# Attention and angle stage taken batch by batch, with token-mixing products placed between the attention steps of the second batch

### What is the reference?

```python
# attention: B, H, S, D = 2, 8, 768, 64; block, window = 32, 16
k_sum = k.reshape(B, H, nb, block, D).max(axis=3)
v_sum = v.reshape(B, H, nb, block, D).mean(axis=3)
scores_l = scale * q @ k^T, kept where |i - j| < window
scores_s = scale * q @ k_sum^T + log(block)
x = softmax([scores_l, scores_s]) @ [v, v_sum]      # then (B, S, 512)

# second layer
theta = x @ w_theta
zr, zi = x * cos(theta), x * sin(theta)
y = einsum('ts,bsd->btd', w_tok_r, zr) + einsum('ts,bsd->btd', w_tok_i, zi)
u = x + y
x = u + maximum(u @ w_ch, 0)

# third layer: d_ff = 1024
u, v = split(gelu_tanh(x @ w_in))
v_s = einsum('ts,bsd->btd', w_sg, layer_norm(v) * g_ln) + b_sg
out = x + (u * v_s) @ w_out
```

### What was edited?

Pairs are taken batch by batch: pairs 0 to 3 are batch 0, pairs 4 to 7 batch 1. After pair 3 the angle stage of batch 0 runs, with four of the eight pieces of w_tok_r split in it. Then attention of batch 1 runs. TensorE takes the real-part products of batch 0 there: products 0 and 1 token by token at the start, products 2 to 4 in two pieces each between the steps of pairs 4 to 6, product 5 around pair 7, product 6 behind it. The angle stage of batch 1 follows, then product 7, and products 8 to 15 (batch 1). The other four pieces of w_tok_r are split during pairs 4 and 5. For batch 1 both halves of a pair use the same two score banks, and the mixing products of batch 0 use banks 0 and 1. The split of w_tok_i begins after product 8 instead of after product 0. The buffers are laid out anew. Core of the diff:

```diff
+        def scores(i, h, g):
+
+            return ps[:, (4 if h == 0 or i >= B0 else 0) + g, :]
...
+        def mix_bank(g):
+
+            return ps[:, g % 2 if g < 8 else 4 + g % KD, 0:CH]
...
+            next_k(7)
+            for n in range(2):
+                load_w(w_tokr, n, J_WR + n, n, 576)
+            sp.wait_ge(pv_done, 8)
+            load_v(5)
+            for n in range(2, 6):
                 load_w(w_tokr, n, J_WR + n, n % 2, 576)
+            sp.wait_ge(scores_done, 10)
+            load_q(6)
+            for n in range(6, JOBS_WR):
+                load_w(w_tokr, n, J_WR + n, n % 2, 576)
+            sp.wait_ge(pv_done, 10)
+            load_v(6)
+            sp.wait_ge(scores_done, 12)
+            load_q(7)
+            sp.wait_ge(pv_done, 12)
+            load_v(7)
...
+            for i in range(B0, PAIRS):
+                if i < PAIRS - 2:
+                    spread_key_max(i + 2)
+                    tree(i + 2)
+                if i < PAIRS - 1:
+                    spread_vmean(i + 1)
+                for n in range(2 * i - 4, min(2 * i - 2, JOBS_WR)):
+                    lo("wr", n, J_WR + n, n % 2)
+            angle_stage(1, 0)
...
+            for b in range(B):
+                act.preload_act_table(ACT.Exp)
+                attention(b)
+                act.preload_act_table(ACT.Sin)
+                angle_stage(b)
...
+            last_pair(B0 - 1)
+            angle_stage(0, JOBS_WR // 2, {})
+
+            masked(B0, 0)
+            add_mixed(0)
+            add_mixed(1)
+            masked(B0, 1)
+            for i in range(B0, PAIRS):
+                if i < PAIRS - 2:
+                    key_max(i + 2)
+                if i < PAIRS - 1:
+                    masked(i + 1, 0)
+                if i < PAIRS - 2:
+                    windows(i + 2)
+                if i > B0:
+                    divide(i - 1, 0, 2)
+                    normalise(i - 1, 0)
+                if i < PAIRS - 1:
+                    masked(i + 1, 1)
+                if i > B0:
+                    normalise(i - 1, 1)
+                for n in range(2 * i - 4, min(2 * i - 2, JOBS_WR)):
+                    hi("wr", n, J_WR + n, n % 2, (J_WR + n) // 2)
+                add_mixed(i - 2)
+            last_pair(PAIRS - 1)
+            angle_stage(1, 0, {0: 6, 6: 7})
+
+            dve.wait_ge(resid_done, NT)
+            for g in range(8, 32):
+                add_mixed(g)
+                if g == 8:
 
                     dve.wait_ge(zi_done, NT)
                     dve.wait_ge(zrl_done, NT)
-                if g < JOBS_WI:
-                    hi("wi", g, J_WI + g, g % 2, (J_WI + g) // 2)
+                if g < 8 + JOBS_WI:
+                    n = g - 8
+                    hi("wi", n, J_WI + n, n % 2, (J_WI + n) // 2)
...
+            def mix(g, j0, j1):
+
+                part, b, h, k = g // 16, g // 8 % 2, g // KD % 2, g % KD
                 wh, wl = ((wrh, wrl), (wih, wil))[part]
                 half, source = ((HALF_R, CH), (CH, S))[part]
-                for k in range(KD):
-                    g = h * KD + (part * 16 + b * 8 + k)
-                    if not (isinstance(g, int) and g < 4):
+                if j0 == 0:
+                    if part == 0:
+                        pe.wait_ge(w_lo, J_WR + JOBS_WR // 2 * (h + 1) if b == 0 else J_WI)
+                    if 2 <= g < 8:
+                        pe.wait_ge(mix_used, g - 1)
+                    elif g >= 12:
                         pe.wait_ge(mix_used, g - 3)
-                    if isinstance(g, int) and g in (2, 3):
-                        pe.wait_ge(zr_done, NT - 3 + g)
-                    z0 = b * TPB * DM + k * P
-                    products(ps[:, 4 + k, 0:CH],
-                             [(zh[:, z0 + j * DM:z0 + j * DM + P], zl[:, z0 + j * DM:z0 + j * DM + P],
-                               wh[:, ds(h * half + j * source, CH)], wl[:, ds(h * half + j * source, CH)])
-                              for j in range(TPB)]).then_inc(mix_done, 1)
-
-            for part in range(2):
-                for b in range(B):
-                    if part == 0:
-                        pe.wait_ge(w_lo, J_WI)
-                        pe.wait_ge(zrl_done, (b + 1) * TPB)
-                    else:
-                        pe.wait_ge(w_lo, J_CH)
-                        pe.wait_ge(zil_done, (b + 1) * TPB)
-                    if (part, b) == (0, 0):
-                        mix(part, b, 0)
-                        mix(part, b, 1)
-                    else:
-                        with pe.Fori(0, 2) as h:
-                            mix(part, b, h)
-
+                    elif g >= 10:
+                        pe.wait_ge(zr_done, NT - 11 + g)
+                last = products(mix_bank(g),
+                                [(zh[b][:, j * DM + k * P:j * DM + k * P + P],
+                                  zl[b][:, j * DM + k * P:j * DM + k * P + P],
+                                  wh[:, h * half + j * source:h * half + j * source + CH],
+                                  wl[:, h * half + j * source:h * half + j * source + CH])
+                                 for j in range(j0, j1)], j0 == 0, j1 == TPB)
+                if j1 == TPB:
+                    last.then_inc(mix_done, 1)
+
+            def mix_by_token(g):
+
+                for j in range(TPB):
+                    pe.wait_ge(zrl_done, g // 8 * TPB + j + 1)
+                    mix(g, j, j + 1)
+                    mix(g + 1, j, j + 1)
+
+
+            pe.wait_ge(warm_set, 1)
+            for n in range(WARM):
+                pe.matmul(ps[:, 7, :], x_nat[:, 0:P], x_nat[:, 0:DM], start=True, stop=True)
+            query_key(0, 0)
+            pe.wait_ge(ident_in, 16)
+            query_key(0, 1)
+            for i in range(B0 - 1):
+                for h in range(2):
+                    query_key(i + 1, h)
+                    turn(i, h)
+
+                    if h == 1:
+                        weigh(i, 0)
+                    elif i:
+                        weigh(i - 1, 1)
+            weigh(B0 - 2, 1)
+            turn(B0 - 1, 0)
+            turn(B0 - 1, 1)
+            weigh(B0 - 1, 0)
+            weigh(B0 - 1, 1)
+
+            turn_x(0)
+            turn_x(1)
+            pe.wait_ge(w_lo, JOBS_ATT)
+            for t in range(TPB):
+                angle(t)
+
+            query_key(B0, 0)
+            mix_by_token(0)
+            query_key(B0, 1)
+            for i in range(B0, PAIRS - 1):
+                for h in range(2):
+                    query_key(i + 1, h)
+                    mix(i - 2, HALF * h, HALF * (h + 1))
+                    turn(i, h)
+                    if h == 1:
+                        weigh(i, 0)
+                    elif i > B0:
+                        weigh(i - 1, 1)
+            weigh(PAIRS - 2, 1)
+            mix(5, 0, HALF)
+            turn(PAIRS - 1, 0)
+            mix(5, HALF, TPB)
+            turn(PAIRS - 1, 1)
+            weigh(PAIRS - 1, 0)
+            weigh(PAIRS - 1, 1)
+            mix(6, 0, TPB)
+            turn_x(TPB)
+            turn_x(TPB + 1)
+            for t in range(TPB, NT):
+                angle(t)
+            mix(7, 0, TPB)
+            pe.wait_ge(resid_done, NT)
+            mix_by_token(8)
+            for g in range(10, 16):
+                mix(g, 0, TPB)
+            for b in range(B):
+                pe.wait_ge(w_lo, J_CH)
+                pe.wait_ge(zil_done, (b + 1) * TPB)
+                for g in range(16 + 8 * b, 24 + 8 * b):
+                    mix(g, 0, TPB)
...
-        return a.reshape((B, H // 2, 2) + a.shape[2:]).swapaxes(0, 1).reshape((PAIRS, 2) + a.shape[2:])
+        return a.reshape((PAIRS, 2) + a.shape[2:])
```

More of the change, by code:

```diff
@@ L50 @@
 PAIRS = B * H // 2
+B0 = PAIRS // B
 HALF = 3
@@ L126, in build @@
-        pt = [[at(f"pt{h}{g}", 166144 + 3072 * h + 1536 * g, GROUP * P) for g in range(2)]
-              for h in range(2)]
[L128 to L133, removed]
+        turns = [at(f"turns{s}", 192512 + 2048 * s, DM) for s in range(2)]
@@ new lines, in build @@
+        qs = [at(f"qs{s}", 48128 + 6144 * s, S) for s in range(2)]
+        vt = [at(f"vt{s}", 60416 + 6144 * s, S) for s in range(2)]
+        ks = [at(f"ks{s}", 143360 + 5760 * s, QTILES * COLS) for s in range(2)]
+        vs = [at(f"vs{s}", 154880 + 6240 * s, QTILES * 2 * DV) for s in range(2)]
+        kt = [at(f"kt{s}", 167360 + 3200 * s, KPAD) for s in range(2)]
+        vtree = [at(f"vtree{n}", 173760 + o, c) for n, (o, c) in
+                 enumerate([(0, 384), (1536, 192), (2304, 96), (2688, 48)])]
@@ new lines, in build @@
+        vsum = [at(f"vsum{s}", 176640 + 96 * s, NBLK) for s in range(2)]
+        vmean = [at(f"vmean{s}", 176832 + 544 * s, 2 * DV) for s in range(2)]
+        mask = at("mask", 177920, 3 * COLS)
+        negmax = [at(f"negmax{s}", 179360 + 64 * s, QTILES) for s in range(2)]
+        den = at("den", 179488, QTILES)
+        rden = at("rden", 179552, QTILES)
```

(255 more changed lines are left out.)

258 lines of the change are left out of this document (86 added, 172 removed).

### What did one profiled run look like?

How to read it: one execution, slowest core, us unless ns; L and a number is a source line. 1 busy time by engine, 2 the same in 40 slices (tenths; PEclk the granted TensorE clock), 3 DMA queues, 4 the chain that set the end, 5 groups by cost and what they waited for, 6 DMA issues and landing times.

```text
span 394.5 us, 6806 instructions
## 1 busy us (share of the span) xinstructions
PE 368.1 (93%) x2606; PEld 325.4 (82%) x2606; DVE 188.7 (48%) x461; ACT 136.9 (35%) x274; POOL 204.1 (52%) x168
## 2 busy tenths in 40 slices
PE   7497867988899999999999999999999999999996
PEld 3376646876699999999998888888888999998885
DVE  2799867799954411222113752420237646234222
ACT  1399958487980110300011112321236501111000
POOL 2789852498987760542445757752008387332100
PEclk9579989999999999999999999999999999999999
DMA  8979954233102300011001111232000010000222
GB/s 259 343 215 330 259 121 115 82 91 112 40 2 80 108 27 0 0 52 57 0 0 54 55 53 61 59 96 80 0 0 2 0 37 18 0 0 28 106 80 106
DMA packets 13307, 30.85 MB, mean 78 GB/s; under 512 B 1632, under 2 KB 2912, under 8 KB 13280
## 3 DMA queue, kind: packets, MB, share of 16 engines
q1 hardware_dynamic: 13280, 30.48, 25.7%
HBM read 27.33 MB, written 3.15 MB: 77 GB/s over the span
## 4 chain that ended last, share of the span: by engine, by line
PE 79%; DVE 11%; DMA 5%; issue 2%; POOL 1%; SPq 1%; ACT 1%; DVEq 0%; POOLq 0%
PE ps L906 75%; DMA vs<-v_win 3%; DMA vt<-v_t 2%; DVE probs L714 2%; PE ps L962 2%; DVE turns L801 1%; DVE wrh L674 1%; DVE xth L746 1%; DVE xtl L748 1%; DVE zr L814 1%; PE ps L943 1%; PE ps L925 1%; DVE x_nat L736 1%; POOL vtree L450 1%; SPq L343 1%
## 5 line engine op out<-in xcount | busy, mean ns | idle before, releaser
L825 DVE TENSOR_TENSOR resid<-resid,ps 128x384 f32<-128x384 f32 x32 | 17.7, 552 | 60.5 <-PE ps L906 60.5
L559 ACT ACTIVATE probs<-probs,negmax 128x120 f32<-128x120 f32 x96 | 30.2, 390 | 14.4 <-DVE negmax L714 14.4
L539 POOL TENSOR_TENSOR vnl<-vraw,vnh x12 | 16.9, 1444 | 34.2 <-ACT vnh L661 34.2
L906 PE MATMUL ps<-wrh,zl 128*128 128x384 f32 (+1 forms) x96 | 32.1, 334 | 0.0
L906 PE MATMUL ps<-wsh,vnl 128*128 128x384 f32 (+1 forms) x96 | 32.1, 334 | 0.0
L906 PE MATMUL ps<-wrh,zh 128*128 128x384 f32 (+1 forms) x96 | 32.1, 334 | 0.0
L906 PE MATMUL ps<-wsh,vnh 128*128 128x384 f32 (+1 forms) x96 | 32.1, 334 | 0.0
L906 PE MATMUL ps<-wrl,zh 128*128 128x384 f32 (+1 forms) x96 | 32.1, 334 | 0.0
L906 PE MATMUL ps<-wsl,vnh 128*128 128x384 f32 (+1 forms) x96 | 32.1, 334 | 0.0
L906 PE MATMUL ps<-wih,zh 128*128 x96 | 32.1, 334 | 0.0
L906 PE MATMUL ps<-wil,zh 128*128 x96 | 32.1, 334 | 0.0
(11 more groups left out here) (118 smaller groups left out, 1036.8 us busy)
## 6 DMA issues: line engine op xcount, KB each, us to landing
vs<-v_win SPq DMA_DIRECT2D x8, 585.0 KB, 7.6
kt<-k_t SPq DMA_DIRECT2D x8, 400.0 KB, 6.5
qs<-q_t SPq DMA_DIRECT2D x8, 384.0 KB, 6.2
vt<-v_t SPq DMA_DIRECT2D x8, 384.0 KB, 6.6
out<-resid SPq DMA_DIRECT2D x12, 256.0 KB, 2.0
raw<-w_tokr SPq DMA_DIRECT2D x8, 288.0 KB, 2.8
raw<-w_toki SPq DMA_DIRECT2D x6, 384.0 KB, 3.1
raw<-w_sg SPq DMA_DIRECT2D x8, 288.0 KB, 2.9
```

The source lines that it names most:

```text
L539: pool.tensor_tensor(rows(vnl[b], j, DM), rows(vraw[b], j, DM), rows(vnh[b], j, DM).bitcast(F32), ALU.subtract).then_inc(vnl_done, 1)
L559: last = act.activation(p, p, ACT.Exp, bias=negmax[s][:, j:j + 1], scale=-1.0)
L825: dve.tensor_tensor(resid_tile(k, c), resid_tile(k, c), ps[:, 4 + k, 0:CH], ALU.add).then_inc(mix_used, 1)
L906: last = pe.matmul(dst, a, b, start=n == 0, stop=n == len(every) - 1)
```

### What were the times without the change?

| | us |
|---|---|
| time, median of 3 runs | 394.66 (392.34 to 397.05) |
| the profiled execution: its own time | 396.28 |
| the profiled execution: span | 394.5 |
| TensorE busy (share of the span) | 368.1 (93%) |
| VectorE busy | 188.7 (48%) |
| ScalarE busy | 136.9 (35%) |
| GpSimd busy | 204.1 (52%) |
| addition of a mixing product into resid, VectorE, mean of one | 0.552 |
| masked scores, VectorE, mean of one 128x120 tile | 0.271 |

### Faster or slower?

New time over old: 1.057, so slower.

The changed kernel takes 417.75 us (median of 4 runs, 416.29 to 419.69); the kernel before, on the same chip, takes 395.83 us. The ratio is 1.057 (95% interval 1.048 to 1.066): the change is slower by 21.9 us. The profiled executions differ by 22.4 us in span (416.9 against 394.5).

What follows compares the result with a forecast made beforehand. The prediction took TensorE as the scarce engine, with only its idle time able to change. From 394.7 us it took off 5 (filled pairs) and 2 (angles), added 5 and 1 (passages) and 7 (stall): about 401 us, range 390 to 411.

Steps and rivals of the forecast that it cites:

- TensorE's work stays the same, so only its idle time can change: Premise for attention, angle stage and mixing: TensorE, the scarce engine, keeps its work; only its waiting can shrink or grow.
- the stall before the imaginary part: In the mixing: w_tok_i pieces and GpSimd's low parts take about 25 us against 18 us of products; TensorE stands 7 us.
- the first passage: From batch 0's angles to batch 1's attention: last tile's tail, then VectorE's additions and masked scores, a loss of 5 us.
- the second: The second passage between stages, whose place the prediction did not spell out: a loss of 1 us.
- the gain in the angle stage: In batch 1's angle stage: VectorE no longer has the split of w_tok_r there, a gain of 2 us.
- filling four pairs wins about 5 us: In batch 1's attention: mixing products fill TensorE's idle time, some 1.2 us in each of four pairs, a gain of 5 us.

### Why was the prediction right and wrong?

It forecast slower, 401 us, and the kernel took 417.75. The direction was right. Three steps failed: a cost of about 8 us was not in the sum, the attention, which was to gain 5 us, lost 4.2 even without that cost, and the premise that only idle time can change was wrong.

**Main cause, not in the sum: the weights of the angle stage, about 8 of the 21.9 us.** The reordered kernel needs all eight pieces of w_theta after four pairs, so it loads and splits two to a pair, through two raw buffers, in the same in-order queue as q, k and v. The load of a piece waits until GpSimd has split the piece before last (the queue stood 23.0 us for this, 7.8 before); the loads of the next pair wait behind it; ScalarE waits for the piece (12.5 us) ahead of the next exponentials, and TensorE for those (up to 7.8 us at once). The prediction priced the passages between stages and never asked what the first stage has to finish sooner. This cause was shown from both sides. The kernel before with two pieces to a pair, and nothing else of the change, took 404.14 us, 7.9 us slower than without. In the changed kernel a buffer for each piece, loaded one step earlier, moved the first angle product from 53.2 to 45.4 us; it was worth 3.7 us alone (414.01 us, with executions that overlap those of the changed kernel), where a piece of w_tok_r was then late, and 7.1 us (411.93 to 404.82) once the second stall below was gone.

**Wrong: "TensorE's work stays the same, so only its idle time can change".** Its instructions stayed the same, 2606, but its busy time rose from 368.1 to 378.6 us. Behind waits of 1.8 to 7.8 us the granted clock was half (1.2 of 2.4 GHz): matmuls of the mixing started 0.32 us apart behind the 4.9 us wait, 0.17 ahead of it, and 0.18 again from 184.8 us on. The Trainium skill, page "TensorE: Matmul & The Clock Gate", section "Part 1: The HAM clock gate", says that the throttled clock is the default and that activity releases it; the trace agrees, with these spacings. A wait thus cost its own length and slower products behind it: without the 4.9 us wait the kernel was 5.8 us faster (6.2 in the span of the profiled execution).

**Right, and nearly to size: the stall before the imaginary part.** Predicted was that only eight products separate the first addition from the imaginary part, and that GpSimd would make TensorE stand 7 us. It stood 4.9 us, with 1.6 us more for the slow products. When VectorE made the six low parts of z instead, the time fell by 5.8 us, to 411.93. From the first addition to the sixth low part it was 24.0 us (25 estimated), and the products left took 19.1 (18 estimated).

**Right in size: the first passage,** from batch 0's angles to batch 1's attention. 5 us were estimated, for the tail of the last tile and for VectorE's additions and masks; 5.3 us were measured. In the trace TensorE stood 2.2 us there for GpSimd's low parts of the last tiles and 1.4 us for VectorE's masks, and the half clock behind the first of these waits cost an estimated 1.4 us more (some ten matmuls 0.32 instead of 0.17 us apart); the prediction had not asked about the clock and priced the additions, which TensorE did not wait for, so the size is in part luck. **Too low: the second,** read as the one from the last angle to the mixing: 1 us against about 2.1 (7.0 without the 4.9 us wait).

**Too low: the gain in the angle stage.** 2 us were estimated, for the splits of w_tok_r that leave VectorE in batch 1's tiles; the last six tiles took 19.3 us and had taken 24.0, the first six 19.4 in both kernels. The mechanism fits, and TensorE's waits for VectorE's angles fell from 3.8 to 1.0 us.

**Wrong in effect: "filling four pairs wins about 5 us".** The products placed between the steps hide more than that against the same order without them: with products 2 to 5 taken behind the attention the kernel took 428.55 us, 10.8 us more. But the attention that they fill is not the attention of before. Without its products it took 80.5 us against 67.5, and still 71.7 us with both stalls removed: 4.2 us lost where 5 were to be won. The rest of its loss, 8.8 us, went with the stalls. The trace shows that attention starts and drains twice now, and that its second half waits for q of the last pair behind pieces of w_tok_r (3.1 us with both stalls removed) with slower products behind that wait. Which of these makes the 4.2 us, or whether it is that both halves of a pair now share two score banks, no run shows; this cause stays open.

With both stalls removed (a buffer for each piece of w_theta, and the six low parts on VectorE) the kernel took 404.82 us, 8.9 over the kernel before. The traces, whose spans differ by 7.9, put that down to the first passage (6.3 us), attention (4.2) and the second passage (2.2), less the 4.7 us of the angle stage; no run took the passages away, so this part is read from the trace and not shown by an experiment. Loading q of pair 7 ahead of w_tok_r moved that wait to w_tok_r and gained nothing (405.87 us).

### What carries over to other kernels?

When a stage is moved forward, list what must be ready when it starts, and check that its loads, raw buffers and splits fit into the shorter time: here the weights, which eight pairs had hidden, cost 7.9 us when they were split two to a pair in four. An engine's order that had slack is a wait as soon as the work between shrinks. And idle time of TensorE is priced with the slower products behind it, not by its own length alone.

### What had not been expected of the hardware

The half clock came behind single waits much shorter than the 4.9 us one. After a wait of 2.46 us (101.2 to 103.6 us in the trace after), the only idle time of TensorE in that stretch of 10 us, scores of one half took 1.48 us, which had taken 0.78 us ahead of it, and nine matmuls of a product 2.88 us instead of 1.6 to 1.8. After a wait of 1.84 us, again the only idle time from 70 to 80 us, matmuls started about 0.32 us apart too, and 0.17 us apart from 82.6 us on:

```profile
76.62 0.34 PE L936 MATMUL ps<-wrh,zl 128*128 128x384 f32 x1
78.80 0.54 PE L936 MATMUL ps<-wrh,zh 128*128 128x384 f32 x1 [1.84 <-POOL zl L472]
79.14 0.52 PE L936 MATMUL ps<-wrl,zh 128*128 128x384 f32 x1
79.45 0.52 PE L936 MATMUL ps<-wrh,zl 128*128 128x384 f32 x1
```

Behind a wait of 1.43 us at 85 us the matmuls of the next product started 0.17 us apart.
